# Windowed attention and two mixing blocks on one core: one unit's step, the last value product's bank, the ring's start and one split moved

**Profiler page.** One profiled execution on the slowest core, in us unless ns is written; L12 is line 12 of the kernel. 1 busy time (PEld: TensorE's weight loads), 2 busy tenths in 40 slices (PEclk: granted clock), 3 DMA queues, 4 the chain that ended last, 5 costly groups with the idle time before them and its releaser, 6 DMA issues.

```text
span 525.7 us, 10133 instructions
## 1 busy us (share of the span) xinstructions
PE 507.4 (97%) x4279; PEld 460.0 (88%) x4281; DVE 271.1 (52%) x507; ACT 228.4 (43%) x401; POOL 97.6 (19%) x67
## 2 busy tenths in 40 slices
PE   7879899999999999999999999999999999999996
PEld 3668789889989989889999899898998989989995
DVE  5988368565755515576226726156261462806260
ACT  3788625567544745473016552314223036224221
POOL 1677813028200550304005000000000000000000
PEclk9999999999999999999999999999999999999999
DMA  8995334004400100202004000200002000020002
GB/s 271 323 272 146 117 123 143 1 19 150 134 2 1 46 24 1 80 2 81 1 1 153 24 1 0 81 2 0 1 1 99 2 2 0 1 82 0 1 8 93
DMA packets 14285, 32.73 MB, mean 62 GB/s; under 512 B 1696, under 2 KB 2080, under 8 KB 14240
## 3 DMA queue, kind: packets, MB, share of 16 engines
q1 hardware_dynamic: 13952, 31.79, 19.7%
q10 hardware_dynamic: 288, 0.30, 0.2%
HBM read 27.36 MB, written 4.72 MB: 61 GB/s over the span
## 4 chain that ended last, share of the span: by engine, by line
PE 89%; DVE 4%; DMA 2%; POOL 2%; ACT 1%; issue 1%; DVEq 0%
PE psum L916 27%; PE psum L918 26%; PE psum L917 26%; PE psum L908 2%; PE psum L895 2%; PE psum L882 2%; DMA vv<-v_dram 2%; PE psum L1002 2%; PE psum L946 1%; DVE probs L681 1%; DVE rowmax L677 1%; PE psum L875 1%; DMA near<-near_dram 1%; POOL z_lo L456 1%; POOL probs L445 1%
## 5 line engine op out<-in xcount | busy, mean ns | idle before, releaser
L916 PE MATMUL psum<-w_tok_hi,z_hi 128*128 128x288 f32 x288 | 87.3, 303 | 2.3 <-POOL z_lo L456 1.1
L917 PE MATMUL psum<-w_tok_lo,z_hi 128*128 128x288 f32 x288 | 84.8, 294 | 0.0
L918 PE MATMUL psum<-w_tok_hi,z_lo 128*128 128x288 f32 x288 | 84.8, 294 | 0.0
L916 PEld LDWEIGHTS psum<-w_tok_hi,z_hi 128*128 128x128 f32 x288 | 54.0, 188 | 3.9 <-issue 1.4
L917 PEld LDWEIGHTS psum<-w_tok_lo,z_hi 128*128 128x128 f32 x288 | 54.1, 188 | 0.0
L918 PEld LDWEIGHTS psum<-w_tok_hi,z_lo 128*128 128x128 f32 x288 | 54.0, 188 | 0.0
L456 POOL TENSOR_TENSOR z_lo<-trig,z_hi 128x1152 fp32r<-128x1152 f32 (+2 forms) x13 | 32.2, 2478 | 60.0 <-ACT z_hi L534 59.9
L743 DVE TENSOR_TENSOR xT<-psum,xT 128x288 f32<-128x288 f32 x32 | 14.5, 456 | 53.5 <-PE psum L918 53.5
L916 PE MATMUL psum<-u_hi,w_ch_hi 128*128 128x288 f32 x128 | 37.8, 295 | 1.2 <-DVE u_lo L754 1.2
L916 PE MATMUL psum<-w_sp_hi,vn_hi 128*128 128x288 f32 x128 | 38.5, 301 | 0.0
L917 PE MATMUL psum<-w_sp_lo,vn_hi 128*128 128x288 f32 x128 | 37.7, 295 | 0.0
(11 more groups left out here) (147 smaller groups left out, 1220.9 us busy)
## 6 DMA issues: line engine op xcount, KB each, us to landing
qk<-qk_dram SPq DMA_DIRECT2D x24, 416.0 KB, 4.8
vv<-v_dram SPq DMA_DIRECT2D x24, 288.0 KB, 4.3
stage<-w_dram SPq DMA_DIRECT2D x20, 256.0 KB, 3.0
out_dram<-result SPq DMA_DIRECT2D x16, 256.0 KB, 2.0
stage<-w_dram SPq DMA_DIRECT2D x14, 288.0 KB, 6.3
out_dram<-result SPq DMA_DIRECT2D x4, 128.0 KB, 2.3
bias<-w_dram SPq DMA_DIRECT2D x1, 288.0 KB, 2.7
near<-near_dram ACTq DMA_DIRECT2D x1, 224.0 KB, 4.1
```

Source lines behind the costliest of these rows:

```text
L916: nc.tensor.matmul(out, sh, mh, start=(first and i == 0), stop=False)
L917: nc.tensor.matmul(out, sh, ml, start=False, stop=False)
L918: last = nc.tensor.matmul(out, sl, mh, start=False, stop=(final and i == len(steps) - 1))
```

**Starting point.**

| what | before |
|---|---|
| time, median of 3 (lowest to highest) | 530.07 us (529.26 to 531.22) |
| span of the profiled execution (the only time kept of it) | 525.7 us |
| TensorE matmul (PE) busy | 507.4 us, 97% |
| VectorE (DVE), ScalarE (ACT), GpSimd (POOL) busy | 52%, 43%, 19% |
| chain that ended last, by engine | PE 89%, DVE 4%, DMA 2%, POOL 2%, ACT 1%, issue 1% |
| granted TensorE clock | 9 tenths or more in all of 40 slices |

**Reference program.**

```python
# attention, B, H, S, D = 4, 8, 576, 64; window 32, dilation 4
scores = scale * np.matmul(q, k.transpose(0, 1, 3, 2))
mask_plain = (rel >= 0) & (rel < window)
mask_dil = (rel >= 0) & (rel < window * dilation) & (rel % dilation == 0)
...
scores = np.where(masks[None, :, :, :], scores, -1000000000.0)
scores = scores - np.max(scores, axis=-1, keepdims=True)
attn = np.exp(scores)
attn = attn / (np.sum(attn, axis=-1, keepdims=True) + 1e-09)
x = np.matmul(attn, v)              # then [B, S, 512]
# first block
theta = x @ w_theta
zr, zi = x * np.cos(theta), x * np.sin(theta)
y = np.einsum('ts,bsd->btd', w_tok_r, zr) + np.einsum('ts,bsd->btd', w_tok_i, zi)
u = x + y
x = u + np.maximum(u @ w_ch, 0.0)
# second block, d_ff = 1024
h = np.maximum(x @ w_in, 0.0)
u, v = h[..., :512], h[..., 512:]
v_n = (v - mean(v)) / np.sqrt(var(v) + 1e-06)
v_s = np.einsum('ts,bsd->btd', w_spatial, v_n) + b_spatial[None, :, None]
out = (u * v_s) @ w_out
```

**Modification.** Four things are moved. The step of unit 16 (turn 13, scores 16, value 12) stands in front of batch 0's mix block 7, no longer behind it. The last value product (unit 23) writes bank 0 in place of 4, and waits until the scores of unit 23 have been centred. The ring, once it is widened, goes through 5, 6, 7 from the one used longest ago, and then 1, 2, 3, 4, 0. The split of the first half of batch 0's u (`("u", 0, 0)`) stands in front of the last rotation of batch 3.

```diff
--- before.py
+++ after.py
@@ -166,11 +166,14 @@
         SCORES, EARLY_SCORES, TURNED, VALUES = 0, 5, 2, 4
         EARLY = 10
         FRONT = 2
-        RING, WHOLE_RING = (5, 6, 7), (5, 6, 7, 0, 1, 2, 3, 4)
+        RING, LATER_RING = (5, 6, 7), (1, 2, 3, 4, 0)
         SPARE = RING[-1]
 
         def scores_at(i):
             return EARLY_SCORES if i % 2 and i < EARLY else SCORES
+
+        def values_at(t):
+            return SCORES if t == NU - 1 else VALUES
 
 
         heat_ready = sem("heat_ready")
@@ -259,18 +262,19 @@
                 order += step(at) + [("mix", b, 2)] + step(at + 1) + [("mix", b, 3)] + step(at + 2) + step(at + 3) + [("mix", b, 4)] + step(at + 4)
                 order += step(at + 5) + xs_of + [("mix", b, 5), ("tile", n, 0), ("tile", n, 1), ("rotate", n, 0), ("mix", b, 6)]
                 order += [("tile", n, 2), ("rotate", n, 1), ("tile", n, 3), ("rotate", n, 2), ("tile", n, 4), ("rotate", n, 3), ("rotate", n, 4)]
-                order += [("split", n, 0), ("mix", b, 7)]
+                order += [("split", n, 0)] + step(at + 6) + [("mix", b, 7)]
             else:
-                order += step(at) + [("split", b, 1)] + step(at + 1) + [("split", b, 2), ("mix", b, 0)] + step(at + 2) + [("split", b, 3)]
+                order += (step(at) if b > 1 else []) + [("split", b, 1)] + step(at + 1) + [("split", b, 2), ("mix", b, 0)] + step(at + 2) + [("split", b, 3)]
                 order += [("mix", b, 1)] + step(at + 3) + [("mix", b, 2)]
                 order += step(at + 4) + step(at + 5) + xs_of + [("mix", b, 3), ("tile", n, 0), ("tile", n, 1), ("rotate", n, 0), ("mix", b, 4)]
                 order += weigh("ch") if n == B - 1 else []
                 order += [("tile", n, 2), ("rotate", n, 1), ("tile", n, 3), ("rotate", n, 2), ("mix", b, 5), ("tile", n, 4), ("rotate", n, 3), ("mix", b, 6)]
+                order += [("u", 0, 0)] if n == B - 1 else []
                 order += [("rotate", n, 4), ("split", n, 0)]
                 if n < B - 1:
                     order.append(("mix", b, 7))
                 else:
-                    order += [("u", 0, 0), ("split", n, 1), ("mix", b, 7), ("u", 0, 1), ("split", n, 2), ("split", n, 3)] + weigh("out")
+                    order += [("split", n, 1), ("mix", b, 7), ("u", 0, 1), ("split", n, 2), ("split", n, 3)] + weigh("out")
             at += 6
         order += [("channel", 0), ("u", 1, 0), ("u", 1, 1), ("o", 0)]
         order += [("mix", B - 1, j) for j in range(NB)]
@@ -305,14 +309,16 @@
             return sum(2 if s == FULL else 1 for _, s in outs[k % 2:k:2])
 
 
-        bank_of, ring_at = {}, 0
+        bank_of, ring, ring_at = {}, RING, 0
         last_user = {i: (xT_ready, NU) for i in range(VALUES + 1)}
         last_user |= {EARLY_SCORES + e: (centered_ready, EARLY) for e in range(2)}
         last_slot = max(i for i, item in enumerate(order) if item[0] == "value")
 
         def use(at, key, freed, count):
-            nonlocal ring_at
-            ring = RING if at < last_slot else WHOLE_RING
+            nonlocal ring, ring_at
+            if at > last_slot and ring is RING:
+                oldest = ring_at % len(RING)
+                ring, ring_at = RING[oldest:] + RING[:oldest] + LATER_RING, 0
             i = ring[ring_at % len(ring)]
             ring_at += 1
             bank_of[key] = (i, last_user.get(i))
@@ -481,7 +487,7 @@
             def heads_over(t):
                 b, k = divmod(t, GB)
                 first = k % UNITS * UQ
-                src = psum[:, VALUES, 0:PAIRS * UQ].rearrange("p (c q) -> p c q", c=PAIRS)
+                src = psum[:, values_at(t), 0:PAIRS * UQ].rearrange("p (c q) -> p c q", c=PAIRS)
                 act.wait_ge(values_mixed, t + 1)
                 if k >= UNITS:
                     nc.scalar.copy(xT[:, 0:PAIRS, b, first:first + UQ], src).then_inc(xT_ready, 1)
@@ -900,12 +906,14 @@
                 values = vv[:, slot, :].rearrange("p (t h d) -> p t h d", t=UT, h=HH)
                 pe.wait_ge(v_in[slot], 16 * (t // SLOTS + 1))
                 pe.wait_ge(probsT_ready, t + 1)
-                if t:
+                if t == NU - 1:
+                    pe.wait_ge(centered_ready, NU)
+                elif t:
                     pe.wait_ge(xT_ready, t)
                 for k in range(UT):
                     for c in range(PAIRS):
                         for e in range(2):
-                            last = nc.tensor.matmul(psum[e * D:(e + 1) * D, VALUES, c * UQ + k * TQ:c * UQ + (k + 1) * TQ],
+                            last = nc.tensor.matmul(psum[e * D:(e + 1) * D, values_at(t), c * UQ + k * TQ:c * UQ + (k + 1) * TQ],
                                                     values[:, k, 2 * c + e, :], probsT[:, t % 2, e * UT + k, c * TQ:(c + 1) * TQ],
                                                     start=True, stop=True)
                 last.then_inc(values_mixed, 1)
```

**Outcome.** New time over old: 0.9939, so faster.

The changed kernel took 526.23 us (median of 14), the kernel before 529.14 us (14) measured with it. The ratio is 0.9939, with a 95% interval of 0.9913 to 0.9965: 0.6% faster, clear of no change.

What follows compares the result with a forecast made beforehand. TensorE was taken to bound the kernel, busy 97% of the span. Four waits, 0.6 + 0.7 + 0.6 + 1.2 = 3.1 us, off 530.07 gave 527.0; forecast 527.1 us, range 525.9 to 529.0.

Steps and rivals of the forecast that it cites:

- The forecast's sum of waits: Four TensorE waits where the change acts, claimed to go: 0.6 + 0.7 + 0.6 + 1.2 = 3.1 us.
- idle time of TensorE is worth its length: Whole kernel: the change is worth the TensorE idle time it removes, 3.1 us; no later wait can swallow it.
- unit 16's step fills 0.6 us: Before batch 0's last mix block, waiting for the last theta tile's bank: unit 16's step fills that 0.6 us gap.
- the last value product and mix block 3 each lose a wait: Last value product waits 0.7 us for unit 22's copy, batch 2's mix block 3 0.6 us for the last copy; both go.
- the first channel product loses 1.2 us: First channel product waits 1.2 us for u_lo; with u_hi cast in ScalarE's 1.75 us gap, u_lo ends near 229.
- some 1.4 was forecast for the delay: Last rotation and batch 3's splits come some 1.4 us later; its first mix block stands about 13 us behind.
- ScalarE's late copy for unit 16's step and the ring's new phase: Rival: units 16 and 17 chain behind VectorE's rotation, a drain is late per batch; some 1 us lost, 531 us.
- 530.07 us would be the start: Time of the kernel before, from which the forecast took off the saved waits: 530.07 us.

**Why the prediction was right.**

It forecast 527.1 us from a start of 530.07, that is 3.0 us saved. Measured side by side, the medians are 529.14 and 526.23 us, 2.9 us saved, ratio 0.9939 (0.9913 to 0.9965). The main cause is that four idle times of TensorE, which bounds the kernel, are gone: one ahead of batch 0's last mix block, one ahead of the last value product, one ahead of batch 2's mix block 3 and one ahead of the first channel product. Between the last rotation of batch 1 and the last matmul the changed kernel took 407.90 us in its profile, the kernel before 411.61.

That 3.0 and 2.9 us lie so close is in part luck. The forecast's sum of waits was 3.1 us, 0.1 us more than it took off, without a reason given; the stretches that hold the four waits became 3.51 us shorter. Executions differed in the clock granted to TensorE: of the changed kernel's 14, six had a mean clock below 0.997, and these took 526.89 to 528.77 us, while those of 0.999 or more took 523.55 to 523.84. For the kernel before, the clocks of its 14 executions were not kept. In 19 later executions three were below 0.997, and the ten of 0.999 or more had a median of 527.6 us, 3.8 us above the changed kernel's.

**That idle time of TensorE is worth its length.** This held up to the first channel product, because TensorE works without a pause of another origin from the last rotation of batch 1 on: the profile after has no wait of it behind 100 us. Each part was put back alone, and each brought its own wait back in its own stretch: unit 16's step 0.96 us, the last value product's bank 0.59 us, the ring's order 0.65 us, the split of u 1.35 us. Their sum is 3.55 us, and all four together gave 3.51 us in the same stretches. Taken whole, from that rotation to the first channel product, the four are 0.96, 0.51, 0.60 and 1.30 us, 3.37 in sum. Behind that product each kernel with one part put back took another 0.31 to 0.54 us more than the changed one, and each had a wait of 0.3 to 0.5 us there, for VectorE's otail_lo. Why it was there in these four and in neither of the other two is open.

**That unit 16's step fills 0.6 us.** The mechanism was right and this term mis-sized: it measured 0.96 us. An idle row counts only the time between a modelled end and the next start; from issue to issue the gap was 0.80 us. And the step had stood directly in front of unit 17's, whose scores wait for unit 16's to be centred. That wait lay in the chain of waits, as two VectorE operations between the scores, but in no idle row, since TensorE's modelled busy time covered it; it was worth another 0.16 us.

**That the last value product and mix block 3 each lose a wait, 0.7 and 0.6 us.** They measured 0.59 and 0.65. It was not given that the two add up, for both hang on ScalarE's copies one behind the other; putting back either alone gave 1.24 us in sum, and both moves together 1.23.

**That the first channel product loses 1.2 us, because u_lo ends near 229 us, before the mix block does.** The gain was 1.35 us. u_lo ended at 230.64 us in a trace that ran 1.56 us late at mix block 3 of batch 2, so at 229.1 on the time scale of the trace before, and the first channel product followed the mix block at once. Batch 3's first z_hi started 1.3 us later by the same reckoning, where some 1.4 was forecast for the delay, and no wait came of it.

**That ScalarE's late copy for unit 16's step and the ring's new phase might turn the gain into a loss of 1 us.** They did not. ScalarE did take up that copy late, at 118.48 us for a turn (the transposes of the probabilities) that began at 113.87, but the next turn on TensorE, that of unit 17's step, came only at 119.91.

**That 530.07 us would be the start.** That median of three executions was 0.9 us above the 529.14 of 14. More important, one profile of each kernel would have hidden the gain, with both spans at 525.7 us. The profiled execution after reached the last rotation of batch 1, ahead of everything that the change touches, 3.75 us late: about 1.0 us because a load of v landed later, and about 2.7 us because TensorE was granted half its clock from 34 to about 41 us. Six of the 14 executions had a mean clock below 0.997 after, three of 19 in the kernel before, one of 10 with unit 16's step put back and two of 10 with the split of u put back. Whether the change alters how often that happens is not shown.

**What to carry to other kernels.**

When one engine is busy for 97% of the span, list its remaining waits by the time at which they end, and ask of each what in the program order, or in the allocation of buffers, stands there without need: here a ring of banks widened at a position that handed out the bank freed last, and a cast queued behind one that was itself waiting. Compare two traces by stretches between marks of the bounding engine, and not by their spans; the stretches between the last rotation of batch 1 and the first channel product repeated to 0.1 us where single executions of one kernel scattered by 5. Group single executions by their mean clock before comparing them. A wait cost between 0.08 us less and 0.17 us more than its idle row here, and one that modelled busy time covers shows in the chain alone.

**What the runs showed of the hardware.**

**The clock fell in some executions and not in others, on the same work.** Before the fall TensorE had been busy for 2.22 us of the 4 from 30 to 34 us; in the kernel before, 1.86 of the 4 us, and its clock stayed at 1.00. So how little TensorE did in that stretch does not by itself decide it. The Trainium skill, in "TensorE: Matmul & The Clock Gate", Part 1, says that the gate has two states, 1.2 and 2.4 GHz; the 0.50 and 1.00 of this trace agree with that.

**A VectorE operation of 6 elements per partition took until GpSimd's ended.** With unit 16's step in front, VectorE's sum of `den` and `guard` began twice in a row while GpSimd's z_lo ran. VectorE after:

```profile
119.53 1.80 DVE L694 TENSOR_TENSOR den<-den,guard 128x6 f32<-128x6 f32 x1
...
124.04 1.81 DVE L694 TENSOR_TENSOR den<-den,guard 128x6 f32<-128x6 f32 x1
```

GpSimd after:

```profile
118.65 2.65 POOL L462 TENSOR_TENSOR z_lo<-trig,z_hi 128x1152 fp32r<-128x1152 f32 x1 [25.07 <-ACT z_hi L540]
...
123.14 2.69 POOL L462 TENSOR_TENSOR z_lo<-trig,z_hi 128x1152 fp32r<-128x1152 f32 x1 [0.35 <-ACT z_hi L540]
```

It ended within 0.03 us of GpSimd's operation both times. The same pair took 1.81 us each in the three kernels that keep the step in front. With the step put back, the first two sums began while no z_lo ran and took 0.17 us; the third began 0.50 us before the end of a z_lo, and took 0.52:

```profile
118.42 0.17 DVE L694 TENSOR_TENSOR den<-den,guard 128x6 f32<-128x6 f32 x1
...
126.91 0.52 DVE L694 TENSOR_TENSOR den<-den,guard 128x6 f32<-128x6 f32 x1
```

By the Trainium skill, "GPSIMD Engine Reference", section 1, Specifications, GpSimd shares its SBUF interfaces with VectorE, with contention where a VectorE instruction has two SBUF inputs, as this one has; the trace agrees, with 1.6 us more than the usual 0.17 each time. It cost the kernel nothing here: TensorE shows no wait there.

**A wait of 0.3 to 0.5 us for otail_lo came in the four experiments' profiles and in neither of the two others.** It lies near 290 us, in a part where the order of work is the same in all six. In the four, ScalarE's cast of otail_hi had itself waited 0.23 to 1.66 us for GpSimd's w_sp_lo, and in the other two for nothing. What decides it stays open.
